# Reordering SyncE's transfers, mask rows through DRAM, softmax denominators on GpSimd and on 128 partitions, and the first head hashed straight into its operands

**Trace summary.** One profiled execution on the slowest core, in us unless ns is written; L12 is line 12 of the kernel. 1 busy time (PEld: TensorE's weight loads), 2 busy tenths in 40 slices (PEclk: granted clock), 3 DMA queues, 4 the chain that ended last, 5 costly groups with the idle time before them and its releaser, 6 DMA issues.

```text
span 713.5 us, 11867 instructions
## 1 busy us (share of the span) xinstructions
PE 654.2 (92%) x3584; PEld 574.4 (81%) x3584; DVE 471.7 (66%) x891; ACT 321.4 (45%) x674; POOL 356.6 (50%) x308
## 2 busy tenths in 40 slices
PE   6499879897989889989999999799999989999997
PEld 2287768786778778879988998788889878898886
DVE  2388868886978787393475378565555797655634
ACT  0278767785867677142144334532222432323210
POOL 1076858686856552470002024286556775666630
PEclk9699999999999999999999999999999999999999
DMA  5174555555454552430000002012211114111102
GB/s 140 37 230 115 152 149 146 159 155 146 133 149 132 149 130 70 157 104 37 1 0 1 1 2 93 24 60 90 87 59 60 60 50 157 60 59 66 53 1 89
DMA packets 29126, 63.59 MB, mean 89 GB/s; under 512 B 5632, under 2 KB 13536, under 8 KB 29088
## 3 DMA queue, kind: packets, MB, share of 16 engines
q1 hardware_dynamic: 27552, 57.54, 26.7%
q0 software_dynamic: 1344, 5.51, 2.7%
q10 hardware_dynamic: 192, 0.07, 0.0%
HBM read 47.92 MB, written 3.19 MB: 72 GB/s over the span
## 4 chain that ended last, share of the span: by engine, by line
PE 60%; DMA 12%; DVE 11%; issue 7%; SPq 7%; ACT 1%; ACTq 1%; DVEq 1%; POOLq 0%
PE bank L681 17%; PE bank L682 16%; PE bank L683 16%; DMA rden_rows<-rden 4%; DMA qk_raw<-kkT 4%; PE bank L724 2%; DMA Q<-Qs 2%; SPq L411 2%; SPq L410 2%; DVE PTl L1256 2%; PE bank L700 2%; PE bank L701 2%; PE bank L738 2%; DVE negated L1241 1%; DVE rden L1277 1%
## 5 line engine op out<-in xcount | busy, mean ns | idle before, releaser
L1241 DVE TENSOR_SCALAR_CACHE_REDUCE negated<-bank 128x768 bf16<-128x768 f32 x96 | 91.1, 949 | 39.6 <-PE bank L701 37.2
L1017 ACT ACTIVATE PTh<-bank 128x384 fp32r<-128x384 f32 x192 | 86.1, 492 | 56.3 <-PE bank L724 54.0
L1256 DVE SCALAR_TENSOR_TENSOR PTl<-bank,PTh 128x384 fp32r<-128x384 f32 x192 | 97.9, 549 | 6.2 <-ACT PTh L1017 5.4
L1022 ACT ACTIVATE Pe<-bank,neg_max 128x768 f32<-128x768 f32 x96 | 86.6, 902 | 10.5 <-DVE negated L1241 10.3
L724 PE MATMUL bank<-cst,Pe 128*128 128x128 f32 x576 | 86.7, 285 | 2.2 <-DVE PTl L1256 1.6
L700 PE MATMUL bank<-KH,Qs 128*128 128x384 f32 x192 | 69.4, 361 | 19.7 <-DMA Q<-Qs 14.9
L681 PE MATMUL bank<-BH,W1H 128*128 128x384 f32 x224 | 76.6, 342 | 6.8 <-DVE U4s L1394 2.6
L724 PEld LDWEIGHTS bank<-cst,Pe 128*128 128x128 f32 x576 | 68.0, 144 | 16.8 <-DVE PTl L1256 9.4
L681 PE MATMUL bank<-W2H,Hh 128*128 128x512 f32 x192 | 74.9, 390 | 2.6 <-DVE Hl L1400 1.4
L682 PE MATMUL bank<-BL,W1H 128*128 128x384 f32 x224 | 76.2, 340 | 0.0
L683 PE MATMUL bank<-W2H,Hl 128*128 128x512 f32 x192 | 76.2, 397 | 0.0
(11 more groups left out here) (150 smaller groups left out, 1505.8 us busy)
## 6 DMA issues: line engine op xcount, KB each, us to landing
w_pair<-w_ch SPq DMA_DIRECT2D x16, 1024.0 KB, 4.8
q_raw<-qqT SPq DMA_DIRECT2D x16, 384.0 KB, 3.9
k_raw<-kkT SPq DMA_DIRECT2D x16, 384.0 KB, 5.7
v_raw<-v SPq DMA_DIRECT2D x16, 192.0 KB, 3.1
Xun<-OT SPq DMA_DIRECT2D x32, 96.0 KB, 3.8
Rden<-rden_rows SPq DMA_DIRECT2D x16, 192.0 KB, 3.3
out<-Y SPq DMA_DIRECT2D x12, 256.0 KB, 2.0
qk_raw<-qqT SPq DMA_DIRECT2D x15, 192.0 KB, 3.6
```

The source lines that it names most:

```text
L1017: nc.scalar.activation(dst, src, ACT.Copy).then_inc(done, 1)
L1022: nc.scalar.activation(Pe[n % 2][:, :].rearrange("p (c n) -> p c n", c=2), bank[:, 2 * (n % 2):2 * (n % 2) + 2, 0:C], ACT.Exp, bias=neg_ma ...
L1241: nc.vector.tensor_scalar(halves(negated[:, :]), bank[:, 2 * (n % 2):2 * (n % 2) + 2, 0:C], -SCALE, NO_MATCH, ALU.mult, ALU.min, accum_out ...
L1256: nc.vector.scalar_tensor_tensor(out=PTl[m][part], in0=pt(n, j).rearrange("p (k q) -> p k q", k=HC), scalar=EVERY_KEY, in1=f32(PTh[m][part ...
```

**Old kernel.**

| what | us |
|---|---|
| median time | 717.44 |
| profiled execution, its time and its span | 715.25, 713.5 |
| busy in the span: PE, DVE, GpSimd, ACT | 654.2, 471.7, 356.6, 321.4 |
| PE waiting ahead of the scores matmul L700 (page, costliest groups) | 19.7, of it 14.9 for Q<-Qs |
| first scores matmul; first hash of head 2; end of attention (L782 of the chain) | 20.34; 33.32; 287.29 |
| one transfer of a mask row group on SyncE's queue (L410 or L411) | 0.71 to 0.88 |
| SyncE lines L410 and L411 in the chain that ended last | 2% of the span each |
| PE busy in the stretches 41 to 280 us and 320 to 360 us | 213.06 of 239; 40.00 of 40 |
| GpSimd busy in 120 to 160 us | 29.82 of 40 |
| GpSimd's last weight piece ends | 318.27 |
| DVE on one tile of the spatial operand beside GpSimd (Vf L1496) | 2.54 |

**Task.**

```python
q_bits = (einsum('bhsd,dk->bhsk', q, proj) > 0)      # the same for k
mask = q_bucket[:, :, :, None] == k_bucket[:, :, None, :]
scores = where(mask, q @ k.T / sqrt(64), -1e9)
attn = exp(scores - max(scores)); attn = attn / (sum(attn) + 1e-9)
x = heads_side_by_side(attn @ v)                     # [2, 768, 512]
# gating MLP: h = relu(x @ w_in) -> u, v; v_s = w_spatial @ norm(v) + b; x = (u * v_s) @ w_out
# channel MLP: out = x + relu((norm(x) * g_ln) @ w_ch1) @ w_ch2
```

**Change tried.**

- The mask rows of a head go from `bits` to DRAM in one transfer and come back in two, instead of eight direct ones.
- The sums are copied by DVE as 128 x 6; GpSimd makes the denominators from them; DVE inverts them as 128 x 6, at tile 5 of the next head in place of tile 3. PE's transpose of the sums is gone. The inverse is stored element by element into its row in DRAM, and read back one head later in SyncE's order.
- `during(h)` has another order. The transfers of the planes are on ACT's queue, and the first loads in another order.
- The first head is hashed by four matmuls from `q_raw` and `k_raw`, and DVE writes the mask rows directly into the operands; ACT loads its table ahead.
- GpSimd splits weight pieces in the passes of heads 2, 4, 6, 8 (four of them, not seven) and completes pairs in those of heads 5, 7, ..., 15; the rest comes behind the attention.
- The software loop's bodies start at tile 6 instead of tile 4.

```diff
@@ -164,7 +165,8 @@
         Rden.append(put("Rden1", [P, S], F32))
-        den_part, den, rden, den_eps = (put(n, [T, P], F32) for n in ("den_part", "den", "rden", "den_eps"))
+        sum_copy = [put(f"sum_copy{s}", [P, T], F32) for s in range(2)]
+        den_part, den, rden = (put(n, [P, T], F32) for n in ("den_part", "den", "rden"))
@@ -375,10 +382,11 @@
                 sp.sem_inc(start, START)
-            sp.sem_inc(rden_done, 1)
-            for start in (rden_out, *moved):
+            for start in (rden_out, row_in[0], *moved):
 ...
             sp.sem_inc(scores_ready, SCORES_START)
+            for start in (hash_mm, bits_made):
+                sp.sem_inc(start, 1)
@@ -399,16 +407,21 @@
+            def store_bits(hh):
+                sp.wait_ge(bits_made, hh + 1)
+                sp.dma_start(bit_rows[hh, :, :], f32(bits[hh % 2][:, :])).then_inc(bits_out[hh % 2], 16)
 ...
                 s = hh % 2
-                sp.wait_ge(bits_made, hh + 1)
+                sp.wait_ge(bits_out[s], 16 * ((hh + 1) // 2))
 ...
                     sp.wait_ge(scores_ready, SCORES_START + T * (hh - 1))
-                for g in range(G):
-                    cols, at = slice(g * W, (g + 1) * W), g * QUAD
-                    sp.dma_start(f32(Q2[s][D:D + MASK, cols]), f32(bits[s][at:at + MASK, :])).then_inc(row_in[s], 16)
-                    sp.dma_start(f32(KL[s][D:D + MASK, cols]), f32(bits[s][at + MASK:at + 2 * MASK, :])).then_inc(row_in[s], 16)
+                rows = bit_rows[hh, :, :].rearrange("(g r) w -> r g w", g=G)
+                for dst, first in ((Q2[s], 0), (KL[s], MASK)):
+                    sp.dma_start(f32(dst[D:D + MASK, :]).rearrange("r (g w) -> r g w", g=G),
+                                 rows[first:first + MASK, :, :]).then_inc(row_in[s], 16)
@@ -431,8 +444,9 @@
-                sp.wait_ge(rden_done, hh + 2)
-                sp.dma_start(rden_rows[hh, :].rearrange("(t p) -> t p", t=T), rden[:, :]).then_inc(rden_out, 16)
+                sp.wait_ge(rden_done, hh + 1)
+                sp.dma_start(rden_rows[hh, :].rearrange("(t p) -> p t", t=T), rden[:, :],
+                             allow_slow_non_contiguous=True).then_inc(rden_out, 16)
@@ -444,21 +458,27 @@
+                if h + 2 < HEADS:
+                    sp.wait_ge(head_split, PARTS * (h + 1))
+                    load_v(h + 2, h % 2)
 ...
                     move(h - 1, 0)
-                    rden_to_rows(h - 1)
-                    move(h - 1, 1)
-                    rden_to_all(h - 1)
+                if h > 1:
+                    rden_to_all(h - 2)
+                if h + 3 < HEADS:
+                    sp.wait_ge(head_split, PARTS * (h + 1) + 4)
+                    load_head(h + 3, (h + 1) % 2)
+                if h + 2 < HEADS:
+                    store_bits(h + 2)
 ...
                     load_qk(h + 3)
+                if h > 0:
+                    move(h - 1, 1)
 ...
                     repeat_q(h + 2)
-                    sp.wait_ge(head_split, PARTS * (h + 1))
-                    load_v(h + 2, h % 2)
-                if h + 3 < HEADS:
-                    sp.wait_ge(head_split, PARTS * (h + 1) + 4)
-                    load_head(h + 3, (h + 1) % 2)
+                if h > 0:
+                    rden_to_rows(h - 1)
@@ -470,26 +490,22 @@
-            sp.wait_ge(planes_clear, 1)
-            for a in range(4):
-                rows = slice(a // 2 * D, (a // 2 + 1) * D)
-                sp.dma_start(planes[rows, a * NB:(a + 1) * NB], proj).then_inc(planes_in, 16)
-            load_both(qk_raw, 0, qk_in)
             load_head(0, 0)
-            load_both(Pe[1], 1, qk1_in)
-            sp.wait_ge(rows_clear, 4)
+            load_both(qk_raw, 1, qk_in)
+            load_head(1, 1)
             sp.dma_start(cst[:, :], consts[:, 0:P]).then_inc(consts_in, 16)
-            load_head(1, 1)
+            load_v(0, 0)
+            store_bits(1)
+            load_qk(2)
+            repeat_q(1)
             spread_rows(1)
-            load_qk(2)
-            load_v(0, 0)
-            repeat_q(1)
 ...
                 during(h)
+            rden_to_all(HEADS - 1)
@@ -550,6 +566,16 @@
+            def denominators(hh):
+                pool.wait_ge(sums_copied, hh + 1)
+                if hh > 0:
+                    pool.wait_ge(rden_done, hh)
+                nc.gpsimd.tensor_scalar(den_part[:, :], sum_copy[hh % 2][:, :], DEN_EPS, S * EVERY_KEY, ALU.min,
+                                        ALU.max).then_inc(den_parted, 1)
+                pool.wait_ge(den_parted, hh + 1)
+                nc.gpsimd.tensor_tensor(den[:, :], den_part[:, :], sum_copy[hh % 2][:, :], ALU.add).then_inc(den_done, 1)
@@ -646,14 +672,18 @@
                         load_piece(n)
-                elif hh % 2:
-                    split_piece((hh - 3) // 2)
-                elif hh >= 4:
-                    complete((hh - 4) // 2)
+                elif hh % 2 == 0 and 2 <= hh < 2 + 2 * KD:
+                    split_piece(hh // 2 - 1)
+                elif hh >= 5 and hh % 2:
+                    complete((hh - 5) // 2)
+                if hh >= 2:
+                    denominators(hh - 2)
                 split_v(hh, s)
+            denominators(HEADS - 2)
+            denominators(HEADS - 1)
 ...
                 complete(p)
-            for n in range(NP - 1, PIECES):
+            for n in range(KD, PIECES):
@@ -708,11 +738,13 @@
-            def turn_sums(hh, s):
-                pe.wait_ge(rden_done, hh + 1)
-                nc.tensor.transpose(bank[0:T, HASH_BANK, SPARE:SPARE + P], sums[:, T * s:T * (s + 1)],
-                                    ident).then_inc(sums_turned, 1)
+            def first_planes(src, side, to):
+                for c in range(2):
+                    last = nc.tensor.matmul(bank[FIRST_BITS:FIRST_BITS + MASK, to + c, 0:C],
+                                            planes[:, side * MASK:(side + 1) * MASK], src[:, c * C:(c + 1) * C],
+                                            start=True, stop=True)
+                last.then_inc(first_hash, 1)
@@ -752,16 +784,7 @@
                     transposes(g0 + n, n)
-                    if n % T == 1 and n > T:
-                        if hashed:
-                            pe.wait_ge(bits_made, hh0 + n // T + 2)
-                        turn_sums(hh0 + n // T - 1, (n // T - 1) % 2)
-                    if first:
-                        if n == 0:
-                            pe.wait_ge(qk_in, 64)
-                            pe.wait_ge(bits_made, 2)
-                            hash_planes(qk_raw)
-                    elif hashed and n % T == 1:
+                    if hashed and n % T == 1:
@@ -986,21 +1008,23 @@
             pe.wait_ge(planes_signed, 1)
+            pe.wait_ge(q_in[0], 16)
+            first_planes(q_raw[0], 0, 0)
+            pe.wait_ge(k_in[0], 16)
+            first_planes(k_raw[0], 1, 2)
 ...
             hash_planes(qk_raw)
-            warm(24)
+            warm(4)
+            pe.wait_ge(first_rows, 2)
             scores(0, 0)
-            pe.wait_ge(bits_made, 1)
-            pe.wait_ge(qk1_in, 32)
-            hash_planes(Pe[1])
 ...
             pe.wait_ge(consts_in, 16)
-            steps(0, range(4), False, first=True)
+            steps(0, range(T), True)
             with pe.Fori(0, NP - 2) as pair:
-                steps(pair, range(4, TILES + 4), True)
-            steps(NP - 2, range(4, TILES), True)
-            steps(NP - 2, range(TILES, TILES + 4), False)
-            steps(NP - 1, range(4, TILES), False, last=True)
+                steps(pair, range(T, TILES + T), True)
+            steps(NP - 2, range(T, TILES), True)
+            steps(NP - 2, range(TILES, TILES + T), False)
+            steps(NP - 1, range(T, TILES), False, last=True)
@@ -1161,12 +1185,12 @@
-            act.wait_ge(rows_clear, 4)
-            act.wait_ge(bits_made, 1)
-            for g in range(G):
-                cols, at = slice(g * W, (g + 1) * W), g * QUAD
-                act.dma_start(f32(Q2[0][D:D + MASK, cols]), f32(bits[0][at:at + MASK, :])).then_inc(row_in[0], 16)
-                act.dma_start(f32(KL[0][D:D + MASK, cols]), f32(bits[0][at + MASK:at + 2 * MASK, :])).then_inc(row_in[0], 16)
+            act.wait_ge(planes_clear, 1)
+            for a in range(4):
+                rows = slice(a // 2 * D, (a // 2 + 1) * D)
+                act.dma_start(planes[rows, a * NB:(a + 1) * NB], proj).then_inc(planes_in, 16)
+            act.wait_ge(warm_ready, 1)
+            nc.scalar.activation(rs[:, 0, :], negated[:, 0:T], ACT.Exp).then_inc(table_loaded, 1)
@@ -1258,17 +1282,17 @@
-            def denominators(hh):
-                turned = bank[0:T, HASH_BANK, SPARE:SPARE + P]
-                dve.wait_ge(sums_turned, hh + 1)
-                passed(dve)
-                nc.vector.scalar_tensor_tensor(out=den_part[:, :], in0=turned, scalar=0.0, in1=den_eps[:, :],
-                                               op0=ALU.is_gt, op1=ALU.mult).then_inc(den_parted, 1)
```

(73 more changed lines are left out.)

**Effect.** Change in run time: +3.2%.

| | before | changed |
|---|---|---|
| median time, us | 717.18 (716.41 to 717.89, 4 runs) | 740.29 (737.44 to 742.94, 4 runs) |
| span of the profiled execution, us | 713.5 | 740.8 |
| second group of transposes starts | 35.57 | 20.62 |
| last product with V starts | 287.1 | 294.79 |
| first result of the spatial product reaches DVE | 327.3 | 352.7 |

The ratio to the kernel before is 1.0322 (95% interval 1.0277 to 1.0367): slower, where 677 us was forecast.

The account below looks back on a forecast made before the run. The prediction took SyncE's queue, not PE, to bound the attention. From 717.4 us it took 33 (attention) and 13 (start) and added 6 (weight pieces behind the attention): 677 us, range 664 to 696.

Parts of the forecast that it names:

- the wait for the stored inverse comes after a head's slack: SyncE's queue in the attention: the wait for the stored inverse moves off the queue, helping a head reach 13.8 us.
- 33 us shorter: Attention from the second tile on: 94 steps at 13.8 us a head take 216 us, not about 252; some stalls stay.
- the landing of 3.74 us: Store of the inverse in the attention's chain before the change: 3.74 us, one of the transfers between two heads' hashes.
- the way to the other side: Inverse stored in 768 elements takes over 12 us, SyncE's cycle passes 17 us a head, end near 722; slower: chance 0.04.
- 13.8 us was forecast for a head: Attention: a head takes 13.8 us instead of 16, with mask transfers and the inverse's wait off SyncE's queue.
- About 13 us shorter: Start: eight issues on ACT's queue, the table load and PE's 7.74 us wait go; second tile near 21 us.
- 6 us were charged to the three weight pieces: Behind the attention: three weight pieces moved there, about 3.9 us each on GpSimd, delay the spatial product; 6 us lost.
- cures of SyncE's queue: Attention: three mask transfers replace eight, and the inverse's wait comes later, both taking obstacles off SyncE's queue.
- a side gain: DVE in the attention: it drops the 0.93 us reciprocal and two small operations.

**Why the prediction was wrong.**

**The main cause.** The change stores the inverse of the softmax sums in 768 pieces of 4 bytes, because it now lies as 128 x 6. Such a store takes 9.1 to 11.7 us to land in the changed kernel's chain, 10.1 on average, where six rows of 512 bytes took 1.7 to 4.0 us in the chain of the kernel before, 3.0 on average. With the same 3 KB written in 128 runs of 24 bytes instead, and nothing changed beside that but the order of the values in the row, the kernel took 658.0 us in place of 740.3; put alone into the kernel before, 128 x 6 with the element store took 817.1 us in place of 715.6. SyncE issues its transfers in order and waited 101.1 us in all for that store; a turn of its loop in the middle of the attention took 19.0 us (17.5 on average over the attention), and PE, which needs 13.3, followed it. PE was granted 0.87 of its clock in 100 to 220 us, and 1.00 with the 24-byte runs. Of its two levels, 2.4 and 1.2 GHz, it had the lower one for part of the time: behind its wait for a raw pair, which ends at 102.5 us, nearly all matmuls stand in the chain of the changed kernel at 0.32 us each, and from 107.07 us on at 0.17, as they do throughout with the 24-byte runs (0.18). That came with the waits and went with them.

**The step that failed.** It was "the wait for the stored inverse comes after a head's slack", so that the attention would become 33 us shorter. The description of the change says that the inverse is read back one head later in SyncE's order. It is in the next turn of the loop, but the store is the last transfer of a turn and its read-back comes after three issues of the next, v and the two transfers of one move: 2.4 us of slack, measured, for a store of 10 us. The sum held nothing for the form of the store, and the landing of 3.74 us that it quoted was of six rows. The 768 elements were named only as the way to the other side: if they took over 12 us, a turn would pass 17 us a head and the kernel end near 722 us. They took less and the kernel was slower still. From the second tile to the last product with V the average was 17.5 us a head, some 8 us more in all than at 17; the wait for the bits, 39.0 us in all, of which the forecast had nothing, stands in nearly every turn beside that for the inverse. The other 12 us came behind the attention.

**What a later wait would have given.** With the read-back moved to the end of SyncE's order, so that there really was slack, the kernel took 716.1 us, no better than before the change. What was issued behind the elements landed late: the bits in 11.7 us in place of 5.7. With the same store on ACT's queue and the inverse made one tile earlier it took 694.7 us. So it was not enough to hide the wait; of what was tried, only another form of the store brought the kernel under 680 us.

**What a head costs.** 13.8 us was forecast for a head once SyncE does not bind. With the 24-byte runs it was 13.3, and 252 us became 211 us from the second tile to the last product with V. That term was sound in mechanism and a little timid, but it presupposed a cheap store. In the changed kernel the same stretch took 274.2 us, 22.7 more than before, where 33 less was forecast: these 56 us are the largest error of the sum.

**The start.** About 13 us shorter was forecast, with the second tile near 21 us. Measured: 20.62 in place of 35.57 us, 15 us shorter, which is right. The first scores come at 14.78 in place of 20.34 us, and PE's wait of 7.74 us ahead of the hash of head 2 is gone, as argued. What the hash in place, the planes' transfers on ACT's queue and the earlier table load give each is not shown; no run takes them apart.

**Behind the attention.** 6 us were charged to the three weight pieces that moved there. The stretch from the last product with V to the first result of the spatial product grew by 17.7 us. Two element stores of 10.1 us each stand in the chain first, so that GpSimd began its first piece 29.1 us after the last product with V, where it had begun 9.8 us after it. Then all six spatial pieces, the three moved ones among them, stand in the chain one behind another, 3.9 us each. So the moved pieces are on the path in the changed kernel, but the stores put them there: with the 24-byte runs the same six pieces are behind the attention too, and the stretch is 38.2 us, against 40.2 before the change. With the pieces put back into the attention, in the kernel with the inverse turned on PE, the time was 668.2 us in place of 664.0. The cost lay in the stores ahead of the pieces, for which the forecast had nothing.

**Order and mask rows.** The forecast named both as cures of SyncE's queue and did not price them apart. With a cheap store made in the old way (PE transposes the sums to 6 x 128, DVE inverts them there, six rows are stored; all else of the change kept) the kernel took 672.5 us. From there, undoing the order gave 678.3, undoing the mask rows 674.5, undoing both 698.4. As ratios to the kernel before, timed beside each, that is 0.9403, 0.9447, 0.9394 and 0.9714. Either one frees enough of the queue: PE is busy for 117 of 120 us in the middle of the attention with one of them undone, as with both in place, and for 104 with both undone. The some 22 us of the two together are a gain that the forecast rightly expected, and the element store hid it.

**DVE.** That DVE drops a reciprocal of 0.93 us and two small operations was named as a side gain. The reciprocal stays on DVE, but takes 0.18 us as 128 x 6. The gain is real: a head takes 13.4 us with it and 14.4 us with all of it on DVE as 6 x 128, and part of that may be the denominators' move to GpSimd. It needs another store than the 768 elements. With the inverse transposed on PE and copied by ACT into six rows the kernel took 664.0 us, a ratio of 0.9234 to the kernel before: the best version found that computes the reference. The 24-byte runs with a read-back that puts the values in order were not tried.

**What to carry to other kernels.**

Price a transfer by the number and size of its contiguous runs on both sides, not by its bytes: here the layout that made an engine's work cheap made the store behind it more than three times as long. Before counting on slack, write down what is issued between a store and the wait for it, and what queues behind the store. When two changes cure one bottleneck, undo each and both: undone alone, each can look worthless.

**What the runs showed of the hardware.**

The landing of a 3 KB store from 128 partitions to DRAM, by its runs: 128 runs 1.6 us, 384 runs 4.5 us (medians), 768 runs 9.1 to 11.7 us in the chain of the changed kernel. From 128 to 384 runs that is 11 ns for each further run, from 384 to 768 some 12 to 19. The issue on SyncE's queue hardly shows it: 0.59 us for the 768 elements, 0.34 us for the 128 runs (medians).

For the store that stands almost alone behind the attention, the transfer engines were not busy for that time. This is the view of transfers of the changed kernel from 308 to 317 us, 40 slices of 0.225 us, where the last element store is alone with one pair of moves:

```profile
DMA  9989997100000000000000000000000000000000
GB/s 321 341 232 212 193 61 5 1 0 0 0 0 0 0 0 0 0 0 0 0 0 0 0 0 0 0 0 0 0 0 0 0 0 0 0 0 0 0 0 0
```

The same view counts 832 packets under 512 bytes, so the 768 elements are among them. All packets are over by about 309.8 us, and the store counts as landed at 317.54. So some 8 us lie between its last packet in the record and its completion. The Trainium skill, page "DMA: Bandwidth & Descriptors", section "Latency and other measured facts", says that the receipt from the target memory is the main part of a transfer's fixed cost of about 2 us, and that the cost is smaller when the memory is lightly loaded. The trace agrees that the greater part of the time lies behind the last packet. In size it differs: some 8 us behind 768 single elements, while this core's engines moved nothing else, and there the measurement decides. The same page lists under "Specifications" that below 512 bytes the transfer engines do a read-modify-write; no run here tells whether that is what takes the time.

What stays open is how the elements delay other transfers. With the store on ACT's queue the bits on SyncE's still took 8.6 us. A move issued 0.6 us ahead of the lone store above landed only 7.8 us after its issue, though all packets were over after 3. And where many transfers follow the elements without a wait, the engines' busy share is 0.86 at 140 GB/s, against 0.62 at 156 GB/s with 24-byte runs. Whether memory, the completion of small writes or the arbitration between queues is behind that, no run here separates.
